# Row maxima read in groups of two PSUM banks instead of one bank at a time, in an attention and feed-forward kernel

**Profiler page.** The page is one execution under the profiler, slowest core; times in us unless marked ns, Lnnn a source line. Parts: engine busy times, 40 slices in busy tenths (PEclk is TensorE's granted clock), DMA queues, the critical chain, the costliest instruction groups (busy, mean ns, idle before and its releaser), DMA issues.

```text
span 659.6 us, 12301 instructions
## 1 busy us (share of the span) xinstructions
PE 651.3 (99%) x4028; PEld 640.3 (97%) x4028; DVE 408.1 (62%) x642; ACT 397.4 (60%) x740; POOL 401.8 (61%) x354
## 2 busy tenths in 40 slices
PE   8899999999999999999999999999999999999998
PEld 7799999999999999999999999999999999999997
DVE  8787888888887853878688767874433232223222
ACT  7888989888988887667465447764433222222220
POOL 6677797979788684989645455986344422222221
PEclk9999999999999999999999999999999999999999
DMA  6656766675576511312200001222212010001001
GB/s 179 184 154 179 192 181 180 179 213 169 160 188 173 149 44 43 83 65 80 49 0 0 0 16 49 81 65 64 65 65 65 17 48 0 0 0 48 1 1 48
DMA packets 35365, 57.32 MB, mean 87 GB/s; under 512 B 7467, under 2 KB 12662, under 8 KB 35318
## 3 DMA queue, kind: packets, MB, share of 16 engines
q1 hardware_dynamic: 35318, 56.72, 30.4%
HBM read 33.29 MB, written 2.40 MB: 54 GB/s over the span
## 4 chain that ended last, share of the span: by engine, by line
PE 93%; DMA 2%; DVE 2%; SPq 1%; ACT 1%; issue 1%; POOL 0%; DVEq 0%; ACTq 0%
PE pH L586 10%; PE py L601 10%; PE pH L585 10%; PE py L600 10%; PE py L602 10%; PE pH L587 10%; PE pm L500 6%; PE po L529 6%; PE ps L514 6%; PE po L530 5%; PE po L531 5%; PE ps L515 5%; DVE part_max L862 1%; SPq L327 1%; DMA k_pack<-kP 1%
## 5 line engine op out<-in xcount | busy, mean ns | idle before, releaser
L1140 POOL TENSOR_TENSOR gl<-fg,gh 128x384 fp32r<-128x384 f32 x96 | 97.3, 1013 | 162.0 <-ACT gh L794 158.5
L868 DVE TENSOR_REDUCE part_max<-pm 128x1 f32<-128x384 f32 x225 | 117.4, 549 | 29.6 <-PE pm L500 28.6
L971 DVE RECIPROCAL fr<-fd 128x384 f32<-128x384 f32 x48 | 122.5, 2552 | 19.2 <-ACT fd L779 18.2
L586 PE MATMUL pH<-xl,win_h 128*128 (+1 forms) x384 | 128.3, 334 | 0.0
L587 PE MATMUL pH<-xh,win_l 128*128 (+1 forms) x384 | 128.3, 334 | 0.0
L585 PE MATMUL pH<-xh,win_h 128*128 (+1 forms) x384 | 128.3, 334 | 0.0
L602 PE MATMUL py<-gh,wout_l 128*128 128x384 f32 x384 | 128.3, 334 | 0.0
L600 PE MATMUL py<-gh,wout_h 128*128 128x384 f32 x384 | 128.3, 334 | 0.0
L601 PE MATMUL py<-gl,wout_h 128*128 128x384 f32 x384 | 128.3, 334 | 0.0
L1073 POOL TENSOR_TENSOR pl<-p,ph 128x576 fp32r<-128x576 f32 x64 | 91.3, 1433 | 39.5 <-ACT p L703 39.5
L697 ACT ACTIVATE ph<-ps 128x576 fp32r<-128x576 f32 x144 | 93.6, 650 | 27.3 <-PE ps L515 23.7
(11 more groups left out here) (86 smaller groups left out, 1266.4 us busy)
## 6 DMA issues: line engine op xcount, KB each, us to landing
kh<-k_hi SPq DMA_DIRECT2D x58, 144.0 KB, 3.1
w_raw<-w_in SPq DMA_DIRECT2D x32, 256.0 KB, 2.7
w_raw<-w_out SPq DMA_DIRECT2D x32, 256.0 KB, 2.6
q_raw<-qT SPq DMA_DIRECT2D x16, 288.0 KB, 3.1
k_pack<-kP SPq DMA_DIRECT2D x16, 288.0 KB, 3.2
v_raw<-v SPq DMA_DIRECT2D x16, 288.0 KB, 3.6
kl<-k_pack SPq DMA_DIRECT2D x32, 144.0 KB, 2.4
q<-q SPq DMA_DIRECT2D x16, 144.0 KB, 2.5
```

The source lines that it names most:

```text
L586: pe.matmul(out, hi, xb, start=False, stop=False)
L868: dve.tensor_reduce(part_max[:, par, j:j + 1], pm[:, at % 2, 0:MC], AX.X, ALU.max).then_inc(m_read, 1)
L971: dve.reciprocal(fr[:, b, :], fd[:, b, :]).then_inc(r_ready, 1)
```

**Old kernel.**

| what | value |
| --- | --- |
| measured time, median of 3 (lowest to highest) | 660.44 us (660.26 to 660.72) |
| span of the profiled execution | 659.6 us |
| PE busy | 651.3 us (99%) |
| DVE busy | 408.1 us (62%) |
| ACT busy | 397.4 us (60%) |
| POOL busy | 401.8 us (61%) |
| in the window from 60 to 180 us: PE, DVE, ACT, POOL busy | 120.0, 98.4, 107.9, 100.9 us |
| idle of PE before its 225 matmuls into `pm` | 1.0 us in all |
| idle of PE before scores, for DVE's `pl` | 0.9 us in all, 3 times |
| idle of DVE before its 225 reductions of `pm` | 29.6 us in all, nearly all for PE |
| granted TensorE clock | 1.00 in every window |

**Task.**

```python
q_pool = q.reshape(B, H, S // 2, 2, D).mean(axis=3)
scores = scale * np.matmul(q_pool, k.transpose(0, 1, 3, 2))
scores = scores - np.max(scores, axis=-1, keepdims=True)
attn = np.exp(scores)
attn = attn / (np.sum(attn, axis=-1, keepdims=True) + 1e-09)
out = np.matmul(attn, v)
x = out.transpose(0, 2, 1, 3).reshape(B * S // 2, H * D)
h = x @ w_in;   x = (h * np.tanh(softplus(h))) @ w_out
h = x @ w_in2;  x = elu(h) @ w_out2
```

**Modification.** The chunks are now taken in 8 groups to a head (7 of two chunks, the last of one). PE fills both banks of `pm` with a group, signals once, and waits before a group until the previous group has been read; DVE reads both banks with one reduction. The tables become one number per step, and the groups of a step stand between the scores and the value product on PE and before the split on DVE. In steps 0 and 1 of a head the last two groups of the next head are done (so `turn_row` stands in step 1, where it stood in step 2), step 2 has no group, and steps 3 to 8 have one each. The start and the first head have their own numbers.

```diff
--- before.py
+++ after.py
@@ -20,11 +20,10 @@
 
 WARM_FIRST, WARM_EARLY, WARM_ROW = 20, 8, 3
 FIRST_ORDER = ((0, 3), (6, 9), (12, 13), (1, 2), (4, 5), (7, 8), (10, 11), (14,))
-EARLY_CHUNKS = (3, 4)
-EARLY_SPLIT = 2
-FIRST_CHUNKS = (((2, 0), (3, 2), (0, 1), (0, 1), (1, 0), (1, 1), (0, 0), (2, 0), (2, 1)), ((1, 0), (2, 0), (2, 0), (1, 0), (1, 1), (2, 1), (1, 0), (1, 0), (2, 0)), ((2, 1), (2, 0), (1, 0), (1, 0), (1, 1), (1, 0), (1, 1), (1, 0), (2, 1)))
-CHUNKS = ((1, 0), (2, 0), (1, 1), (0, 0), (1, 1), (2, 1), (1, 0), (1, 0), (2, 1))
-SPLIT_PLACE = (2, 1, 0, 1, 2, 1, 1, 2, 1)
+EARLY_GROUPS = (2, 2)
+EARLY_SPLIT = 1
+FIRST_GROUPS = (1, 2, 1, 1, 1, 1, 1, 1, 1)
+GROUPS = (1, 1, 0, 1, 1, 1, 1, 1, 1)
 INVERT_AT = 4
 
 
@@ -232,22 +231,24 @@
         def score_ap(n, kt):
             return score_bank(n, kt)[:, :, 0:HQ]
 
-        def step_chunks(n):
-            return FIRST_CHUNKS[n] if n < len(FIRST_CHUNKS) else CHUNKS
-
-        def chunks_at(n, kt, late):
-
-            counts = step_chunks(n)
-            begun = sum(EARLY_CHUNKS) + sum(sum(map(sum, step_chunks(h))) for h in range(n))
-            begun += sum(map(sum, counts[:kt])) + (counts[kt][0] if late else 0)
-            for c in range(begun, begun + counts[kt][late]):
-                head = 1 + c // NCH
+        def step_groups(n):
+            return GROUPS if n else FIRST_GROUPS
+
+        def groups_at(n, kt):
+
+            begun = sum(EARLY_GROUPS) + sum(sum(step_groups(h)) for h in range(n)) + sum(step_groups(n)[:kt])
+            for g in range(begun, begun + step_groups(n)[kt]):
+                head = 1 + g // NG
                 if head < HEADS:
-                    yield head, c % NCH
-
-        def chunk_count(n, j):
-
-            return NCH * (n - 1) + j
+                    yield head, g % NG
+
+        def group_count(n, g):
+
+            return NG * (n - 1) + g
+
+        def group_chunks(g):
+
+            return range(2 * g, min(2 * g + 2, NCH))
 
         def at_step(table, task, n, kt):
             return table[task][n % 2] == kt
...
@@ -490,15 +491,18 @@
                     if t in (2, QT - 1):
                         mm.then_inc(row_built, 1)
 
-            def max_chunk(n, j):
-
-                at, (t, c) = chunk_count(n, j), divmod(j, 3)
-                wait(pe, m_read, at - 1)
-                if j == 0:
+            def max_group(n, g):
+
+                at = group_count(n, g)
+                if g == 0:
                     pe.wait_ge(kh_spread, 64 * (n + 1))
                     pe.wait_ge(q1_spread, 64 * (n + 1))
-                pe.matmul(pm[:, at % 2, 0:MC], q1[:, n % 3, t * P:t * P + P], kh[n % 3][:, c * MC:c * MC + MC],
-                          start=True, stop=True).then_inc(m_filled, 1)
+                wait(pe, m_read, at)
+                for bank, j in enumerate(group_chunks(g)):
+                    t, c = divmod(j, 3)
+                    mm = pe.matmul(pm[:, bank, 0:MC], q1[:, n % 3, t * P:t * P + P],
+                                   kh[n % 3][:, c * MC:c * MC + MC], start=True, stop=True)
+                mm.then_inc(m_filled, 1)
 
             def scores(n, kt):
                 par = n % 2
@@ -539,19 +543,18 @@
                 warm(1)
             warm(WARM_EARLY)
             pe.wait_ge(first_read, NG - 1)
-            for j in range(2):
-                max_chunk(1, j)
+            max_group(1, 0)
             warm(WARM_ROW)
             build_row()
             pe.wait_ge(first_read, NG)
             pe.wait_ge(q2_preset[0], 1)
             pe.wait_ge(kl_preset[0], 2)
-            for j in range(2, EARLY_CHUNKS[0]):
-                max_chunk(1, j)
+            for g in range(1, EARLY_GROUPS[0]):
+                max_group(1, g)
             for kt in range(AHEAD - 1):
                 scores(0, kt)
-            for j in range(EARLY_CHUNKS[0], sum(EARLY_CHUNKS)):
-                max_chunk(1, j)
+            for g in range(EARLY_GROUPS[0], sum(EARLY_GROUPS)):
+                max_group(1, g)
             scores(0, AHEAD - 1)
 
             for n in range(HEADS):
@@ -566,11 +569,9 @@
                     nxt = ahead(n, kt)
                     if nxt is not None:
                         scores(*nxt)
-                    for head, j in chunks_at(n, kt, 0):
-                        max_chunk(head, j)
+                    for head, g in groups_at(n, kt):
+                        max_group(head, g)
                     pv(n, kt)
-                    for head, j in chunks_at(n, kt, 1):
-                        max_chunk(head, j)
 
 
             def g1(layer, t, f, u):
@@ -609,7 +610,7 @@
 
             wait_scored(pe, HEADS, -2)
             wait_scored(pe, HEADS, -1)
-            pe.wait_ge(m_read, NCH * (HEADS - 1))
+            pe.wait_ge(m_read, NG * (HEADS - 1))
             for f in range(4):
                 g1(0, 0, f, f)
             for layer in range(2):
@@ -862,11 +863,12 @@
                 dve.tensor_reduce(part_max[:, 0, first:first + step * (wide - 1) + 1:step], first_banks(g)[:, 0:wide, 0:MC],
                                   AX.X, ALU.max).then_inc(first_read, 1)
 
-            def max_chunk(n, j):
-                at, par = chunk_count(n, j), n % 2
+            def max_group(n, g):
+                at, par, chunks = group_count(n, g), n % 2, group_chunks(g)
                 dve.wait_ge(m_filled, at + 1)
-                dve.tensor_reduce(part_max[:, par, j:j + 1], pm[:, at % 2, 0:MC], AX.X, ALU.max).then_inc(m_read, 1)
-                if j == NCH - 1:
+                dve.tensor_reduce(part_max[:, par, chunks[0]:chunks[-1] + 1], pm[:, 0:len(chunks), 0:MC],
+                                  AX.X, ALU.max).then_inc(m_read, 1)
+                if g == NG - 1:
                     dve.wait_ge(m_read, at + 1)
                     turn_row(n)
 
@@ -924,7 +926,7 @@
                 first_group(g)
             dve.wait_ge(first_read, NG)
             turn_row(0)
-            max_chunk(1, 0)
+            max_group(1, 0)
             dve.wait_ge(q2_preset[0], 1)
             dve.wait_ge(row_built, 2)
             dve.tensor_copy(q2[0][D:D + 1, 3 * P:SQ], po[D:D + 1, 1, 0:SQ - 3 * P]).then_inc(row_spread, 8)
@@ -933,24 +935,17 @@
                 if nxt is not None and nxt[1] in VKT[nxt[0] % 2]:
                     split_p(*nxt)
 
-            for j in range(1, EARLY_CHUNKS[0] + EARLY_SPLIT):
-                max_chunk(1, j)
+            for g in range(1, EARLY_GROUPS[0] + EARLY_SPLIT):
+                max_group(1, g)
             split_p(0, 0)
-            for j in range(EARLY_CHUNKS[0] + EARLY_SPLIT, sum(EARLY_CHUNKS)):
-                max_chunk(1, j)
+            for g in range(EARLY_GROUPS[0] + EARLY_SPLIT, sum(EARLY_GROUPS)):
+                max_group(1, g)
             split_p(0, 2)
             for n in range(HEADS):
                 for kt in range(KT):
-                    if SPLIT_PLACE[kt] == 0:
-                        split_ahead(n, kt)
-                    for head, j in chunks_at(n, kt, 0):
-                        max_chunk(head, j)
-                    if SPLIT_PLACE[kt] == 1:
-                        split_ahead(n, kt)
-                    for head, j in chunks_at(n, kt, 1):
-                        max_chunk(head, j)
-                    if SPLIT_PLACE[kt] == 2:
-                        split_ahead(n, kt)
+                    for head, g in groups_at(n, kt):
+                        max_group(head, g)
+                    split_ahead(n, kt)
                     if kt == INVERT_AT and n % 2 == 0 and n > 0:
                         invert(n // 2 - 1)
```

More of the change, by code:

```diff
@@ L361, in spread_row @@
                 par = m % 2
-                sp.wait_ge(q2_preset[par], 1)
+                sp.wait_ge(q2_preset[m % 2], 1)
                 sp.wait_ge(max_ready, m)
```

**After the run.** Slower: a run takes 1.3% more time than it did.

The changed kernel takes 668.92 us (median of 4 runs, 668.44 to 669.8) against 660.36 us of the kernel before in the same runs: a ratio of 1.0127, 95% interval 1.0112 to 1.0141, or 8.6 us slower. The span of its profiled execution is 666.4 us. In every run with both numbers the measured time is 2.0 us longer than the span, so the profiled execution of the kernel before (span 659.6 us) was one of 661.6 us, about 1.2 us above its median; that is why the two profiles lie only 6.8 us apart.

What follows compares the result with a forecast made beforehand. TensorE was taken to bound the attention stage. Stalls of 10.5 us, about 1 us at the start and perhaps 1 us elsewhere, less 3 to 5 us, gave about +8 us: 668.0 us, from 662.5 to 672.5.

Steps and rivals of the forecast that it cites:

- The main cause: Step 1 of heads 1 to 14: VectorE's last read and row turn precede tile 4's split, stalling TensorE before tile 6's scores.
- The size of the gap: TensorE's stall before tile 6's scores: about 0.6 us in even heads, 0.9 in odd ones, 10.5 us in all.
- The gain set against it: At TensorE's chunks: half as many waits and signals, and small gaps that may close, 3 to 5 us less.
- The half of the term that spoke of waits and signals: At TensorE's chunks: half as many waits and signals, forecast together with closing gaps at 3 to 5 us less.
- VectorE's time: Chunk reads: two chunks in 0.95 us instead of twice 0.55, about 1 us less per head, off the path.
- Single buffering: Groups without a second buffer: about 1 us more at the start, stalls of perhaps 1 us elsewhere where ScalarE is late.

**Why the prediction was right, and where its terms were off.**

**The main cause, as forecast.** The change finishes a head's row of maxima in step 1 instead of step 2, so on VectorE, which works in the order of its program, the read of the last chunk and the turn of the row (reduction and transposes, 1.05 us) come ahead of the split of tile 4. TensorE's scores of tile 6 overwrite the bank that this split reads, and TensorE had no other slack: in 14 heads it now stands for 0.55 us (once 0.60, once 0.84) and loses another 0.11 us in starting again, 9.5 us in all. With only the turn moved behind the split the kernel took 663.5 us instead of 668.9, and the kernel before, its chunks still read singly but in the changed places, took 669.3 us. The Trainium skill, page "PSUM — Partial Sum Buffer", section "Engine vs sequencer instructions", calls VectorE's queue strict FIFO; the traces agree: in no head does the split, whose input was ready in the middle of the turn, go ahead of it.

**The size of the gap.** The prediction had 0.6 us in even heads and 0.9 us in odd ones, 10.5 us. Even heads measured 0.55 to 0.60 us, odd ones the same 0.55. The 0.9 rested on tile 3's split ending 0.65 us into step 1 and so delaying the last read by 0.3 us. In the kernel before it ends 0.56 us after the start of step 1's first chunk (129.72 after 129.16 us), held by ScalarE's pass over the tile. In the changed kernel it ends 0.39 us after that start (133.11 after 132.72), when the chunk is ready to be read, so it delays nothing: step 0 now has two chunks where it had one, which puts 0.17 us more of TensorE's work between the scores of tile 3 and this chunk, and ScalarE's pass ends 0.40 us ahead of it where it was 0.24. That is read from the traces; no run varied it. The one odd head with nearly the forecast gap, head 1 with 0.84 us, has it from something else: the transposes of its turn start 0.3 us late, for a reason that was not sought. The 0.11 us of starting again was not in the sum. So one term was 2.5 us too high and one of 1.5 us was missing.

**The gain set against it.** The prediction took 3 to 5 us off for half as many waits and signals at TensorE's chunks and for gaps that would close. Gaps did close: 0.22 us per head in step 5, 3.1 us. Lines from the timelines of ScalarE, VectorE and TensorE in the kernel before:

```profile
118.32 0.65 ACT L699 ACTIVATE ps<-ps 128x576 f32<-128x576 f32 x1
119.00 0.76 DVE L890 TENSOR_TENSOR pl<-ps,ph 128x576 fp32r<-128x576 f32 x1
119.67 1.13 DVE L868 TENSOR_REDUCE part_max<-pm 128x1 f32<-128x384 f32 x2
120.58 0.72 PE L500 MATMUL pm<-kh,q 128*128 128x384 f32 x2
```

The split of tile 6 begins when ScalarE's pass over the tile has ended (118.97 us), the two reads stand behind it until 120.80, and the second chunk of step 5 starts 0.11 us late and the value product behind it another 0.11 us. Step 3, which had no chunk, now has a group, and the gap is not there; in a grouped kernel whose step 3 is empty again it is back, 0.2 us. The half of the term that spoke of waits and signals measured nothing: with TensorE's gaps taken off, by the distances of its starts, a head takes 14.6 us in the kernel before, in the changed one, in a grouped one with better places and in one with single reads in those places, which has nearly twice as many waits and signals as the grouped ones.

**VectorE's time.** It was rightly said to lie off the path, but put at 1 us saved per head. Its reads fell by 8.6 us over 15 heads, 0.6 us a head. The joint read takes 0.95 to 0.96 us where two adjacent single reads take 1.01 to 1.02 together, and not twice 0.55. The Trainium skill, page "Perfetto Trace Analysis", section "Optimizing Scalar/DVE Operations", says that grouping can help if the engine is saturated; here VectorE was busy 98 of 120 us and TensorE 119.6, and the saving bought nothing.

**Single buffering.** Forecast as about 1 us at the start and perhaps 1 us elsewhere. The start has two gaps of 1.3 us where there had been 0.9 and 0.6, each with its restart. Whether that costs time is open: head 0 ended 0.5 us later in this pair of profiles, but in three kernels with the start of before untouched its end scatters over 36.97, 37.15 and 38.23 us. Elsewhere TensorE loses 0.08 and 0.11 us in most odd heads, 1.3 us, as forecast.

**What was missed.** The first group of the next head moved from step 4 to step 3, and its transfers of `q1` do not always arrive by then. The gap ahead of tile 6's scores hid this in the changed kernel; with that gap removed three ways the kernel stayed at 663.5 to 663.9 us, TensorE began four of the groups 0.09 us after the last of these transfers had landed, and only with the first group back in step 4 did the kernel reach 660.9. The two costs are waits in a row, and time won at the first is in part spent at the second: mending the order alone gives back 5 us of 8, mending the start of the next head's chunks as well gives the other 3.

Together: 9.5 - 3.1 + 1.3 = 7.7 us over the heads, against 8.6 measured; the remaining 0.9 us is not pinned down. The prediction of 668.0 us was 0.9 us low. Its mechanism held; that it came so near is in part luck, since the terms that were too high and the one that was missing offset each other.

**What to carry to other kernels.**

Where one engine is always busy and the others serve it, price a change by the deadline of each operation that the busy engine waits for, counted from what stands ahead of it in its own engine's queue; the busy time saved on the servant is worth nothing. A block of work that serves a later need (here the turn of a row) belongs behind the operation that the busy engine waits for, or in a step where another engine does that operation, and "a step sooner" has to be checked against every input of what moves, transfers included. When a gap is removed and less comes back than it measured, look for a second wait that it had hidden, and keep two single-bank reads rather than one joint read when the writer can use the first bank while the second is still being read.

**What was not expected of the hardware.**

- Two adjacent single-bank reductions on VectorE (128x384 each) take 1.01 to 1.02 us together, though one alone takes 0.55, and the joint one 0.95 us: adjacent reads overlap by 0.09 us, so joining them saves 0.06 us and not 0.15.
- A TensorE that waited for a semaphore lost about 0.11 us more behind the wait: the second matmul started 0.24 us after the first instead of 0.13. This stood behind every long gap before scores in the attention stage, in all kernels; behind a single chunk of 384 columns it was 0.08 us.
